# Low parts of the last five weight tiles held until after the change of layer, and the last high part on VectorE

### What does this kernel compute?

```python
def _attn_ref(q, k, v):
    ...
    q_pool = q.reshape(B, H, S // factor, factor, D).mean(axis=3)
    scores = scale * np.matmul(q_pool, k.transpose(0, 1, 3, 2))
    scores = scores - np.max(scores, axis=-1, keepdims=True)
    attn = np.exp(scores)
    attn = attn / (np.sum(attn, axis=-1, keepdims=True) + 1e-09)
    return np.matmul(attn, v)

def _moe_ref(x, w_in, w_out):          # layer 1
    h = x @ w_in
    g = np.maximum(0.01 * h, h)
    return g @ w_out

def _moe2_ref(x, w_in, w_out):         # layer 2
    h = x @ w_in
    sp = np.where(h > 20.0, h, np.log1p(np.exp(np.minimum(h, 20.0))))
    g = h * np.tanh(sp)
    return g @ w_out
```

### What was edited?

GpSimd's ten operations on tiles 27 to 31 (`HELD` is 11) wait until the low parts of layer 1's result are made and for a numerator each, from unit 52 to unit 61. ScalarE makes the high parts of tiles 30 and 31 four units and more later, in steps 56 and 58. In the last unit VectorE makes the denominator one place earlier, ahead of the low part of the unit before, and the high part in place of ScalarE.

```diff
--- before.py
+++ after.py
@@ -50,6 +50,8 @@
     NB = TOK // BLK
     LAG, NU, NG, NR = 4, 4, 5, 3
     FIRST_W, EARLY = 3, 6
+
+    HELD = 11
     EXP20 = 485165195.40979
     NM = NB * NF
     UNITS = 2 * NM
@@ -360,6 +362,9 @@
             def split_w_lo(u, h):
                 c = slice(h * DM, (h + 1) * DM)
                 pool.wait_ge(w_hi_done, u + 1)
+                if u >= NF + HELD:
+                    pool.wait_ge(y_lo_done, DT * NB)
+                    pool.wait_ge(numer_done, LAG + 1 + 2 * (u - NF - HELD) + h)
                 pool.tensor_tensor(w_slot(1, u % NF, c.start, c.stop), w_raw[:, u % NR, c],
                                    w_slot(0, u % NF, c.start, c.stop).bitcast(F32), ALU.subtract).then_inc(w_lo_done, 1)
 
@@ -511,7 +516,7 @@
                     slope(s)
                 elif NM <= s < UNITS:
                     expo_of_hidden(s)
-                if NM <= s - 2 < UNITS:
+                if NM <= s - 2 < UNITS - 1:
                     hi_of_mish(s - 2)
                 if s >= LAG and (s - LAG) % NF == NF - 1:
                     y_of_block((s - LAG) // NF)
@@ -520,8 +525,12 @@
                 if s + EARLY < NF:
                     split_w_hi(s + EARLY)
                 done = s - LAG - 1 - (NB - 1) * NF
-                if 0 <= done < NF:
+                if 0 <= done < HELD + NR:
                     split_w_hi(NF + done)
+
+                for late in range(HELD + NR, NF):
+                    if s == NM + LAG + 4 + 2 * (late - HELD - NR):
+                        split_w_hi(NF + late)
 
         @block.vector
         def _(dve):
@@ -630,12 +639,16 @@
                 dve.tensor_tensor(g_lo[:, u % NG, :], g_raw[:, u % 3, :], g_hi[:, u % NG, :].bitcast(F32),
                                   ALU.subtract).then_inc(g_lo_done, 1)
 
-            def mish_gate(u):
+            def mish_denominator(u):
                 m = u - NM
                 r, w = expo[:, m % 2, :], numer[:, m % 2, :]
                 dve.wait_ge(guess_done, m + 1)
                 dve.scalar_tensor_tensor(out=denom[:, :], in0=w, scalar=2.0, in1=r, op0=ALU.add, op1=ALU.mult)\
                     .then_inc(newton_step, 1)
+
+            def mish_gate(u):
+                m = u - NM
+                r, w = expo[:, m % 2, :], numer[:, m % 2, :]
                 dve.wait_ge(newton_step, 3 * m + 1)
                 dve.scalar_tensor_tensor(out=r, in0=denom[:, :], scalar=2.0, in1=r, op0=ALU.subtract, op1=ALU.mult)\
                     .then_inc(newton_step, 1)
@@ -644,6 +657,12 @@
                     .then_inc(newton_step, 1)
                 dve.wait_ge(newton_step, 3 * m + 3)
                 dve.tensor_tensor(g_raw[:, u % 3, :], up_bank(u), w, ALU.mult).then_inc(gate_done, 1)
+
+            def hi_of_last():
+                u = UNITS - 1
+                dve.wait_ge(gate_done, NM)
+                dve.wait_ge(down_done, u - NG + 1)
+                dve.tensor_copy(g_hi[:, u % NG, :], g_raw[:, u % 3, :]).then_inc(m_hi_done, 1)
 
             def y_of_block(bk):
                 for dt in range(DT):
@@ -665,10 +684,16 @@
                     numerator(s)
                 if s >= LAG and (s - LAG) % NF == NF - 1:
                     y_of_block((s - LAG) // NF)
+                if s == UNITS:
+                    mish_denominator(s - 1)
                 if NM <= s - 2 < UNITS:
                     lo_of_mish(s - 2)
+                if NM <= s - 1 < UNITS - 1:
+                    mish_denominator(s - 1)
                 if NM <= s - 1 < UNITS:
                     mish_gate(s - 1)
+                if s == UNITS:
+                    hi_of_last()
 
         @block.tensor
         def _(pe):
```

### Where does the old version spend its time?

One profiled execution on the slowest core, in us unless ns is written; L12 is line 12 of the kernel. 1 busy time (PEld: TensorE's weight loads), 2 busy tenths in 40 slices (PEclk: granted clock), 3 DMA queues, 4 the chain that ended last, 5 costly groups with the idle time before them and its releaser, 6 DMA issues.

```text
span 628.0 us, 12916 instructions
## 1 busy us (share of the span) xinstructions
PE 617.9 (98%) x5172; PEld 552.2 (88%) x5172; DVE 438.8 (70%) x878; ACT 314.3 (50%) x595; POOL 245.8 (39%) x203
## 2 busy tenths in 40 slices
PE   7999999999999999999999999999999999999997
PEld 7866666666666789999999999999999999999997
DVE  4788888888888457734333343349999988888886
ACT  3677777777778624212111133345555644545452
POOL 3877877878779479500000036654100000000000
PEclk9999999999999999999999999999999999999999
DMA  8724426336313035400000014331000100001001
GB/s 275 221 75 147 109 99 184 81 115 186 76 53 94 11 112 190 135 2 1 1 1 1 0 34 134 113 123 34 1 1 2 51 0 2 2 0 51 1 2 51
DMA packets 18604, 43.43 MB, mean 69 GB/s; under 512 B 4080, under 2 KB 5616, under 8 KB 18544
## 3 DMA queue, kind: packets, MB, share of 16 engines
q1 hardware_dynamic: 18544, 42.61, 22.7%
HBM read 31.52 MB, written 2.36 MB: 54 GB/s over the span
## 4 chain that ended last, share of the span: by engine, by line
PE 91%; DVE 5%; DMA 1%; issue 1%; POOL 1%; ACT 1%; SPq 0%; DVEq 0%; ACTq 0%; POOLq 0%
PE ps L785 31%; PE ps L814 29%; PE ps L762 13%; PE ps L728 9%; PE ps L744 8%; PE ps L718 1%; DVE numer L624 1%; DMA q_first<-in_q_dram 1%; PE ps L683 1%; DVE numer L622 1%; DVE expo L640 1%; DVE denom L637 1%; DVE g_lo L630 1%; DVE g_raw L646 0%; DVE numer L643 0%
## 5 line engine op out<-in xcount | busy, mean ns | idle before, releaser
L785 PE MATMUL ps<-x_hi,w_st 128*128 128x384 f32 x768 | 213.3, 339 | 0.0
L814 PE MATMUL ps<-g_hi,w_st 128*128 128x384 f32 x768 | 210.5, 335 | 1.8 <-DVE x_lo L652 1.2
L363 POOL TENSOR_TENSOR w_st<-w_raw,w_st 128x512 fp32r<-128x512 f32 x64 | 89.7, 1428 | 141.4 <-ACT w_st L444 141.4
L814 PEld LDWEIGHTS ps<-g_hi,w_st 128*128 128x128 f32 x768 | 140.1, 188 | 2.8 <-issue 1.5
L785 PEld LDWEIGHTS ps<-x_hi,w_st 128*128 128x128 f32 x768 | 140.5, 188 | 0.9 <-issue 0.7
L785 PE MATMUL ps<-x_lo,w_st 128*128 128x384 f32 x384 | 129.9, 338 | 0.0
L814 PE MATMUL ps<-g_lo,w_st 128*128 128x384 f32 x384 | 128.6, 335 | 0.0
L357 POOL TENSOR_SCALAR prob<-prob,recip 128x1152 f32<-128x1152 f32 x72 | 88.6, 1232 | 39.5 <-DVE recip L572 39.0
L554 DVE TENSOR_SCALAR_CACHE_REDUCE prob<-ps 128x1152 f32<-128x1152 f32 x72 | 97.7, 1357 | 5.6 <-PE ps L728 3.4
L603 DVE TENSOR_TENSOR g_raw<-ps,g_raw 128x384 f32<-128x384 f32 x48 | 26.7, 555 | 102.8 <-ACT g_raw L468 102.8
L413 ACT ACTIVATE prob<-prob,negmax 128x1152 f32<-128x1152 f32 x72 | 91.4, 1269 | 5.7 <-DVE prob L554 5.7
(11 more groups left out here) (59 smaller groups left out, 592.4 us busy)
## 6 DMA issues: line engine op xcount, KB each, us to landing
w_raw<-in_w_dram SPq DMA_DIRECT2D x32, 512.0 KB, 3.5
q_st<-q_raw SPq DMA_DIRECT2D x28, 288.0 KB, 4.8
v_all<-in_v_dram SPq DMA_DIRECT2D x16, 288.0 KB, 3.3
q_raw<-in_q_dram SPq DMA_DIRECT2D x7, 576.0 KB, 4.0
k_even<-in_k_dram SPq DMA_DIRECT2D x8, 288.0 KB, 4.2
k_odd<-in_k_dram SPq DMA_DIRECT2D x8, 288.0 KB, 5.0
out_dram<-y_out SPq DMA_DIRECT2D x12, 192.0 KB, 2.0
q_raw<-in_q_dram SPq DMA_DIRECT2D x2, 288.0 KB, 4.2
```

The lines of the kernel that those rows point to most:

```text
L363: pool.tensor_tensor(w_slot(1, u % NF, c.start, c.stop), w_raw[:, u % NR, c], w_slot(0, u % NF, c.start, c.stop).bitcast(F32), ALU.subtrac ...
L785: last = pe.matmul(up_bank(u), w_slot(a, ft, kt * P, kt * P + P), (x_hi, x_lo)[b][:, kt, tokens(bk)], start=(kt == 0 and n == 0), stop=(kt ...
L814: last = pe.matmul(down_bank(dt), w_slot(a, ft, DM + dt * P, DM + dt * P + P), (g_hi, g_lo)[b][:, u % NG, :], start=(ft == 0 and n == 0), ...
```

### How fast was the old version?

| | |
|---|---|
| time, median of 3 runs | 630.03 us (629.6 to 632.15) |
| profiled execution | 629.76 us, span 628.0 us |
| TensorE busy, share of the span | 617.9 us, 98% |
| VectorE busy | 438.8 us, 70% |
| ScalarE busy | 314.3 us, 50% |
| GpSimd busy | 245.8 us, 39% |
| granted TensorE clock | 1.0 throughout |
| up and down of one unit without a wait, chain of waits | 2.12 + 2.08 us |
| start of one numerator to the next on VectorE, GpSimd idle, timeline | 447.87 to 451.65 us |
| TensorE busy from 430 to 440 us, and from 615 to 628 us | 8.76 of 10 us, 9.57 of 13 us |

### Did it help?

New time over old: 1.0047, so close to no change.

The changed kernel takes 633.37 us (median of 7 runs, 631.55 to 635.69) against 629.89 us before (629.6 to 632.15). The ratio is 1.0047, 95% interval 1.0035 to 1.0059. That is 3.0 us slower by the ratio and 3.5 us by the two medians, and 633.37 us lies outside the range of the prediction.

A forecast was written before the change was run, and what follows sets the result against it. TensorE was taken to bound both MLP layers at 4.20 us a unit. From 630.0 us, 0.2 for the middle and 0.6 for the tail were subtracted, giving 629.2 us, between 627.4 and 630.6 us.

The forecast's parts named there:

- The old waits at the change of layer would go: At the change of layer, TensorE's waits of 1.2 and 0.5 us should go, nearly 1.9 us in all with issue time.
- The same cost would return as a lag of VectorE, and be paid at the gate of unit 61: Units 52 to 61: VectorE's lag grows from 1.1 to 4.7 us, about 3 us is bearable, some 1.7 us of stall returns.
- 0.8 us per GpSimd operation: Units 52 to 61: each operation costs VectorE 0.8 us against 0.42 us of room, so it falls behind 0.4 us a unit.
- The prediction's own other side: Units 52 to 61: at 1.1 us an operation the lag reaches 7 us, some 4 us of stall returns, time 631.5 us.
- The clock: TensorE's granted clock behind a wait: the prediction names no such term and gives it no size.
- The tail, from the last up to the end of the last down: Last unit: the earlier denominator gains 0.48 us and the last cast on VectorE about 0.15 us, together 0.63 us.

### Why was the prediction wrong?

The main cause of the 3 us: the ten GpSimd operations that make low parts of weights, moved into units 52 to 61, each cost VectorE 1.11 us in steps that have only 0.42 us of room against TensorE's 4.20 us a unit (one up and one down). VectorE's lag grows until the last half of the last weight tile, which GpSimd begins only behind VectorE's numerator of unit 61, is late for up of unit 63. There TensorE stands still for 3.05 us, and then runs 3.10 us at a granted clock of 0.51. With that one gate moved to unit 60 the kernel took 1.0004 of the time before instead of 1.0047; with the same order but operations of 64 columns in place of 512, the others left out, it took 0.9958, and the profile names no wait of TensorE in the two MLPs.

- **The old waits at the change of layer would go: right.** TensorE had waited 1.2 us for layer 1's low parts and 0.5 us for a gate's low part; the trace after has neither. With operations of 64 columns, whose cost is nearly gone, TensorE's way from the change of layer to the last up is 2.08 us shorter than before, near the 1.9 us that were counted.
- **The same cost would return as a lag of VectorE, and be paid at the gate of unit 61: right in mechanism.** The prediction named the numerator of unit 61, up of unit 63, and a lag of about 3 us that this gate can bear. At unit 52 VectorE's step starts 1.4 us late where 1.1 us had been estimated.
- **0.8 us per GpSimd operation: this step failed.** It was taken below the 1.1 us that a row of the trace before showed, because VectorE's low part that starts ahead of GpSimd would keep running. It does keep running (0.55 us), but the denominator behind it then waits until GpSimd is done: it starts 0.22 us after GpSimd's operation of 1.46 us and takes 1.66 in place of 0.55 us. The step grows to 4.88 us, 0.68 us over a unit and not 0.4. Over nine units that is 2.5 us more lag, so instead of 1.7 us of stall there are about 4.5 (the loss of 6.24 us against an unbroken 46 x 4.20 us, less 1.7 us by the clock): 3.05 us for the tile, 0.9 us for two gates, and some 0.2 us around each of the three waits. The prediction's own other side, 1.1 us an operation and some 4 us of stall, was what happened.
- **The clock was left out, a term put at nothing without a reason.** That other side was put at 631.5 us. It counted the wait alone; in the trace a slow stretch begins 0.5 us after the wait and costs 1.7 us more. It does not come in every run: of the seven runs of the changed kernel the one with a mean granted clock of 1.000 took 631.55 us, the six at 0.995 to 0.997 took 633.02 to 635.69 us, though the mean does not say where their clock fell. Without a slow stretch, then, the time would still be outside the range, which ended at 630.6 us.
- **The tail, from the last up to the end of the last down: right, and slightly under-counted.** Predicted was a gain of 0.63 us, 0.76 us in the trace after, and 0.77 us with nothing but the new order in the last unit (ratio 0.9985, 0.9973 to 0.9997). VectorE has no idle time left between the last gate and the last low part, and the last downs run back to back in 10.44 us.

The Trainium skill, page "SBUF — State Buffer", section "SBUF: two separate sides", says that a VectorE instruction with two inputs in SBUF and a GpSimd instruction that reads SBUF exclude each other, and that whichever starts first holds the shared ports for its whole length while the other blocks. The trace agrees: the denominator takes 1.66 us beside GpSimd and 0.55 us alone, and it ends 0.42 us after GpSimd's operation, be that 1.46 or 0.48 us long. By that rule the cost is the rest of GpSimd's operation, not a share of it.

Not settled: why the clock fell behind a wait of 3.05 us and not behind one of 1.4 us, and why one run of seven kept it, was not varied further.

### What carries over to other kernels?

Work of an off-path engine that blocks a busy one is not made cheap by spreading it: compare its cost per unit with the room of the blocked engine in that unit, here 1.11 against 0.42 us, and put it where that engine is idle, as it is in layer 1 (before the change VectorE was busy 7.38 of the 20 us from 380 to 400 us); whether these ten can be made that early no run here tried. When work is gated on an engine that may run late, count from the late time whether the gate still holds its deadline, and move the last gate forward first: one gate was worth 2.7 of the 4.2 us lost. Price a long wait of TensorE with the slow clock that may follow it, here 1.7 us behind 3.05 us.

### What did the runs show of the hardware?

- GpSimd's operation of 512 columns took 1.46 us and cost VectorE 1.11 us; one of 64 columns took 0.48 us and cost 0.13 us. In both the cost is the operation's length less 0.35 us, near the 0.30 us for which VectorE's low part still ran when GpSimd's first operation began (434.14 + 0.55 against 434.39 us).
- After a wait of 3.05 us TensorE began at a granted clock of 1.00 and fell 0.5 us later to 0.51, about 1.2 GHz, for 3.10 us; after a wait of 1.4 us with the last gate moved the clock stayed at 1.00. The Trainium skill, page "TensorE: Matmul & The Clock Gate", section "What's actually happening", describes the slow clock as the default that activity releases; the rows agree, in that the fall follows the one long standstill, though with a delay.
- The same stretch of program can run at either clock: over the first 20 us the clock was granted at 0.91 in the traces of the narrow operations and of the moved gate, and at 1.00 in the other three.
